# Reciprocal sums of the first attention applied through a diagonal in the transposing product, in an attention and two expert layers on one core

**Profile.** One profiled execution on the slowest core, in us unless ns is written; L12 is line 12 of the kernel. 1 busy time (PEld: TensorE's weight loads), 2 busy tenths in 40 slices (PEclk: granted clock), 3 DMA queues, 4 the chain that ended last, 5 costly groups with the idle time before them and its releaser, 6 DMA issues.

```text
span 2006.9 us, 43153 instructions
## 1 busy us (share of the span) xinstructions
PE 1986.3 (99%) x13501; PEld 1906.0 (95%) x13501; DVE 1479.1 (74%) x3145; ACT 817.7 (41%) x1762; POOL 1431.2 (71%) x1748
## 2 busy tenths in 40 slices
PE   9999999999999999999999999999999999999999
PEld 6999999999989999999889999999999999999998
DVE  8876868756597777777777777777778777777777
ACT  7665656545334333333343333333343333333332
POOL 5545545465589989999967777777797777777774
PEclk9999999999999999999999999999999999999999
DMA  5444434222468888788788666666667666666664
GB/s 154 127 119 116 122 111 117 87 72 82 157 253 297 311 317 299 290 311 313 287 312 320 240 234 257 241 236 261 235 248 271 248 230 266 237 235 259 238 239 160
DMA packets 131988, 446.91 MB, mean 223 GB/s; under 512 B 27936, under 2 KB 61216, under 8 KB 119584
## 3 DMA queue, kind: packets, MB, share of 16 engines
q1 hardware_dynamic: 131584, 445.14, 60.9%
q10 hardware_dynamic: 288, 0.30, 0.0%
HBM read 323.24 MB, written 122.16 MB: 222 GB/s over the span
## 4 chain that ended last, share of the span: by engine, by line
PE 92%; DVE 3%; POOL 3%; issue 1%; DMA 1%; ACT 1%; DVEq 0%; POOLq 0%; ACTq 0%; SPq 0%
PE bank L1100 33%; PE bank L1168 24%; PE bank L1033 10%; PE bank L1229 10%; PE bank L1040 10%; PE bank L1024 2%; PE bank L986 1%; POOL fhl L868 1%; PE bank L998 1%; POOL ehl L860 1%; DMA kept<-fhl 1%; PE bank L982 1%; PE bank L956 0%; DVE fw L1812 0%; PE bank L1186 0%
## 5 line engine op out<-in xcount | busy, mean ns | idle before, releaser
L1100 PE MATMUL bank<-xh,ehl 128*128 128x384 f32 x2688 | 734.4, 336 | 6.2 <-issue 2.6
L1100 PEld LDWEIGHTS bank<-xh,ehl 128*128 128x128 f32 x2688 | 490.0, 188 | 13.1 <-issue 5.3
L1100 PE MATMUL bank<-xl,ehl 128*128 128x384 f32 x1344 | 450.1, 335 | 0.0
L1848 DVE SCALAR_TENSOR_TENSOR z_half<-bank,gate,z_half 128x256 f32<-128x256 f32 (+1 forms) x555 | 317.5, 572 | 53.3 <-PE bank L1168 40.8
L775 POOL TENSOR_TENSOR wl<-stage,wh 128x256 fp32r<-128x256 f32 x256 | 203.8, 817 | 131.8 <-ACT wh L1303 130.6
L1168 PE MATMUL bank<-fhl,accr 128*128 128x256 f32 x2016 | 261.4, 282 | 0.9 <-DVE z_rest L1848 0.7
L1168 PEld LDWEIGHTS bank<-fhl,accr 128*128 128x128 f32 x2016 | 256.4, 190 | 1.5 <-issue 1.4
L1100 PEld LDWEIGHTS bank<-xl,ehl 128*128 128x128 f32 x1344 | 252.7, 188 | 1.2
L1168 PE MATMUL bank<-fhl,gs 128*128 128x256 f32 x1953 | 253.4, 282 | 0.1
L1168 PEld LDWEIGHTS bank<-fhl,gs 128*128 128x128 f32 x1953 | 247.6, 190 | 1.2 <-issue 0.3
L1848 DVE SCALAR_TENSOR_TENSOR z_rest<-bank,gate,z_rest 128x256 f32<-128x256 f32 x366 | 224.4, 613 | 30.2 <-PE bank L1168 29.0
(11 more groups left out here) (155 smaller groups left out, 3794.3 us busy)
## 6 DMA issues: line engine op xcount, KB each, us to landing
ehl<-kept SPq DMA_DIRECT2D x64, 1792.0 KB, 8.9
fhl<-kept SPq DMA_DIRECT2D x64, 1792.0 KB, 7.7
kept<-ehl SPq DMA_DIRECT2D x32, 1792.0 KB, 7.9
kept<-fhl SPq DMA_DIRECT2D x32, 1792.0 KB, 6.6
stage<-in_moe_w_in_dram SPq DMA_DIRECT2D x64, 256.0 KB, 2.5
stage<-in_moe_w_out_dram SPq DMA_DIRECT2D x64, 256.0 KB, 2.6
fw<-in_moe_w_dram SPq DMA_DIRECT2D x32, 512.0 KB, 6.2
ew<-in_moe_w_dram SPq DMA_DIRECT2D x32, 256.0 KB, 2.7
```

The source lines that it names most:

```text
L1100: done = pe.matmul(ps, w[r][:, a, kc, :], x[:, b, kc, :], start=(first and kc == 0 and w is eh and x is xh), stop=(kc == 1 and w is el), s ...
L1848: dve.scalar_tensor_tensor(out=z, in0=ps, scalar=weight, in1=z, op0=ALU.mult, op1=ALU.add).then_inc(q_read, 1)
```

**Old kernel.**

| what | value |
| --- | --- |
| time, median of 3 runs | 2010.18 us (2007.6 to 2011.44) |
| profiled execution: its own time, its span | 2008.64 us, 2006.9 us |
| TensorE busy | 1986.3 us, 99% of the span |
| VectorE, ScalarE, GpSimd busy | 1479.1, 817.7, 1431.2 us |
| granted TensorE clock | 1.00 of full speed in every stretch asked for |
| VectorE busy in the stretch 16 to 24, 24 to 32, 32 to 40 us | 7.59, 7.28, 7.46 us of 8 |
| scalings of the first attention on VectorE (L1649), 8 to 50 us | 15.55 us, 42 operations |
| TensorE waiting at the gate's sums (L1241) for VectorE | 1.8 us in 3 waits: 1.05 in the first unit, 0.36 in each of the next two |
| TensorE's tiles (L1229) waiting for z_sb on VectorE, 540 to 620 us | 0.71 and 0.21 us in the first unit, 0.79 and 0.78 in the next two |
| TensorE waiting for z_rest in the last step (L1168) | 0.7 us, one wait |
| GpSimd, one subtraction of 128 x 256 (L775) | 817 ns |

**Reference program.**

```python
scores = np.where(mask, scale * q @ k.T + bias, -1e9)         # mask: 0 <= i - j < 128
attn = np.exp(scores - scores.max(-1)); attn /= attn.sum(-1) + 1e-9
x = attn @ v                                                  # -> 2304 x 512
r = np.maximum(x @ w_in, 0); x = (r * r) @ w_out              # 2048 hidden
P = np.exp(x @ w_gate - max)                                  # 2304 x 8
for _ in range(8):
    P /= P.sum(1, keepdims=True) + 1e-9; P /= P.sum(0, keepdims=True) + 1e-9; P *= N / E
out = sum(P[:, e:e+1] * (np.maximum(x @ w1[e], 0) @ w2[e]) for e in range(E))
```

**Modification.** The normalization of the first attention is no longer done by VectorE. GpSimd writes for each block two diagonal matrices of the reciprocal sums (`shares`, identity times reciprocal), and TensorE, where it transposed with the identity, multiplies the unnormalized probabilities with these diagonals. Beside it the places of the gate's points, the banks of the last step, the engine of two operand mixtures between the first and second pass, and the order of one operand's low part are changed.

```diff
+        shares = sb("shares", [P, 2, 2, P], fp32, placed["xr"] - KC * S * 2 * 4)
...
-        GATE_TILES = ((0, 1), (0, 4), (2, INSIDE), (1, 1), (1, 4), (3, INSIDE), (2, 1), (2, 4), (3, 0))
+        GATE_TILES = ((0, 1), (0, 3), (0, 5), (2, INSIDE), (1, 5), (3, INSIDE), (2, 5), (4, INSIDE), (3, 5))
...
-        end_ps = [bank[6], bank[7], *bank[0:4]]
+        end_ps = [bank[2], bank[3], bank[6], bank[7], bank[4], bank[5]]
+
+        def second_banks(t, unit):
+
+            if t == 2 and final(unit[0], unit[1], unit[2] + 1):
+                return bank[0], bank[1]
+            return u_ps[t % 2], v_ps[t % 2]
...
+            def shares_of(j):
+
+                nq, _ = span(j % QT)
+                pool.wait_ge(dve_chain, 2 * j + 2)
+                if j > 1:
+                    pool.wait_ge(pT_done, j - 1)
+                pool.tensor_tensor(shares[0:nq, j % 2, :, 0:nq],
+                                   ident[0:nq, 0:nq].unsqueeze(1).to_broadcast([nq, 2, nq]),
+                                   rinv[0:nq, j % 2, :].unsqueeze(2).to_broadcast([nq, 2, nq]),
+                                   ALU.mult).then_inc(norm_done, 1)
+
             def stretch(events, n0, u0):
                 for what, *a in events:
+                    if what == "slot" and u0 == 0 and 0 < a[1] <= STEPS:
+                        shares_of(a[1] - 1)
                     if what == "w" and u0 == 0:
...
             for s in range(UE):
-                if s < 3:
-                    mixture(1, s + 1, xt[1])
+                if s == 0:
+                    mixture(1, 1, xt[1])
                 weights(0, E - 1, s, s == UE - 1)
...
                     for h in range(2):
-                        last = pe.transpose(ps[:, kt, h, 0:nq], prob_of(b, j)[0:nq, h, kt * P:(kt + 1) * P],
-                                            ident[0:nq, 0:nq])
+                        last = pe.matmul(ps[:, kt, h, 0:nq], prob_of(b, j)[0:nq, h, kt * P:(kt + 1) * P],
+                                         shares[0:nq, j % 2, h, 0:nq], start=True, stop=True)
...
-                (at4, atu), (at53, at2) = halves(u_ps[t % 2]), halves(v_ps[t % 2])
+                (at4, atu), (at53, at2) = (halves(z) for z in second_banks(t, unit))
...
                 if k == 0 and t == 2:
-                    wait_alone(pe, q_read, F * 15 + after_read(4, 0))
+                    if final(unit[0], unit[1], s + 1):
+                        pe.wait_ge(raw_done, F * 4 + 8)
+                    else:
+                        wait_alone(pe, q_read, F * 15 + after_read(4, 0))
...
-                if j < 2:
+                if j == 2:
                     pe.wait_ge(q_read, F * 15 - 15 + after_read(4, 1))
-                if j == 2:
-                    pe.wait_ge(raw_done, F * 4 + 4)
...
                 if before:
+                    if b == 0 and j > 2:
+                        dve.wait_ge(norm_done, j - 2)
                     dve.wait_ge(dve_chain, b * (2 * STEPS) + (2 * j - 1))
                     dve.reciprocal(inv, sums).then_inc(dve_chain, 1)
...
-                if before:
+                if before and b:
                     dve.wait_ge(dve_chain, b * (2 * STEPS) + 2 * j)
                     for h in range(2):
                         p = prob_of(b, j - 1)[0:nq, h, columns(b, j - 1)]
...
+            def mixture_of_two(i):
+
+                first, second = slice(2 * NH, 3 * NH), slice(3 * NH, 4 * NH)
+                o, a, b = ((1, x_all[:, 2:4, second], 0), (3, x_all[:, 2:4, first], 1))[i - 2]
+                dve.wait_ge(x_t, 4 + i)
+                dve.tensor_tensor(xt[1][:, o, :, :], a, xt[1][:, b, :, :], ALU.subtract).then_inc(x_t, 1)
+
...
-                later(2)
                 part(0, 2)
                 part(1, 2)
...
-                operands(1)
+                operands(1, 2)
                 later(5, 6)
...
+                if ending and s < 2:
+                    mixture_of_two(s + 2)
```

More of the change, by code:

```diff
@@ L1834, in read @@
                 rest, half = z_rest[p][:, t, :], z_half[p][:, t, :]
-                u, v = u_ps[t % 2], v_ps[t % 2]
+                u, v = second_banks(t, unit)
                 z, ps, tile = ((half[:, UX:DM], u[:, UX:2 * UX], p * TH + TH // 2 + t),
```

**Forecast.** TensorE was taken to bound the kernel, busy 1986.3 of 2006.9 us. First attention 5 us slower, gate points +0.4, expert weights -1.5, xl -1.3, last step -0.7: about 2 us more, so 2012 us, between 2006 and 2017.

**Effect.** Change in run time: +0.49%.

The change makes the kernel slower: 2019.46 us median (2017.93 to 2025.0) against 2010.63 us for the kernel before, a ratio of 1.0049 with a 95% interval of 1.0035 to 1.0063. I had forecast 2012 us. The profiled execution took 2017.93 us, its span is 2016.2 us, 9.3 us over that of before.

What follows compares the result with a forecast made beforehand.

Steps and rivals of the forecast that it cites:

- GpSimd's diagonals mostly fit beside its weight pieces: First attention: GpSimd's making of the diagonals, some 0.8 us a block, was to fit mostly beside its weight pieces.
- The true product against the transpose: First attention: a full-sized true product costs 0.10 us more on 56, half that on 16 small ones: 6.4 us.
- What VectorE's scalings kept from TensorE: First attention: the 15.55 us of scalings kept TensorE waiting only 2.5 us, of which some 1.4 would be saved.
- The rest of the change: Outside the first attention: gate points +0.4 us, expert weights -1.5, low part (xl) -1.3, last step -0.7.
- The waits for GpSimd's expert weights: TensorE's waits for GpSimd's late expert weights, 1.5 us, should all vanish.
- That for the low parts: TensorE's wait for the low part xl, 1.9 us, should lose about 1.3.
- the early second point: First hidden unit: two gate points two tiles apart, less than VectorE's chain needs, add about 2.7 us.
- The rival: A true product costs no more than a transpose and freed VectorE closes every wait: about 2004 us; faster by over 0.2%: 0.13.

**Why the prediction was wrong.**

The change was forecast to add about 2 us, and it added 8.8 in the medians. **The main cause is that GpSimd made the first diagonals too late.** TensorE stood still for 5.5 us at the start of the first attention and 0.8 us more a block later, and its granted clock was 0.73 and 0.63 of full in the two stretches behind. Moving GpSimd's set-up work and its weight pieces behind the first diagonals, and nothing else, brought the end of the first attention from 63.5 to 55.2 us and the median from 2019.46 to 2011.53 us (from 1.0049 to 1.0015 times the kernel before). Of these 8.3 us, 4.6 are the later first product (12.80 against 8.19 us) and 3.7 were lost behind it, mostly to the lowered clock. With filler matmuls in the standstill the clock stayed full and the attention ended at 61.3, 2.2 us sooner, although the first product came later still. The sum over the kernel: the idea without GpSimd's diagonals costs 5.2 us, the diagonals in mended order 0.6, their lateness 8.3, together 14.1, and the rest gives 4.9 back.

Point by point:

- **"GpSimd's diagonals mostly fit beside its weight pieces": this step failed.** It compared amounts of work, 0.8 us a block, and left out the order. One diagonal pair took 0.61 us, and in steady state it did fit: with the order mended the attention ended at 55.2 us, against 54.6 with products but no diagonals at all. But GpSimd worked its list in order. Six bias operations (6.78 us) and three memsets stood before the first diagonals, which were made at 12.04 us from reciprocals ready at 7.5, and a weight piece waiting for its transfer until 13.9 us stood before the second, made at 15.99. The trace of the kernel before had this to read: there the bias operations and memsets ran until 12.15 us and the first weight piece started at 14.03.
- **The true product against the transpose, forecast at 6.4 us: the direction was right, the size was not.** With VectorE out of the way, products instead of transposes moved the attention's end from 44.8 to 54.6 us. Of these 9.8 us, 1.0 lies before the first transpose or product, where TensorE ran slower in one of the two executions. A full group of four went from 0.53 to 0.98 us, or from 0.56 to 1.06 after a pause, so 0.11 to 0.13 each where I had taken 0.10. The transposes' 0.44 us came from the chain of waits, which counts them only from the modelled end of the matmul before; in the timeline that group took 0.52. The tail blocks' group went from 0.39 to 1.03, 0.16 each, where I had taken half of 0.10: with half the columns a product was hardly shorter. The Trainium skill ("TensorE: Matmul & The Clock Gate", section "Terms") gives the transpose mode as four times faster for FP32. Here the ratio of group times was 1.9 for full and 2.7 for small tiles.
- **What VectorE's scalings kept from TensorE, forecast at 1.4 us of the 2.5 in the list of waits: too small.** Leaving the scalings out (39 operations in the trace, not 42), with transposes kept, ended the attention 4.6 us earlier, 3.6 counted from its first transpose. Matmul ends are modelled, so short waits can vanish inside the records; that this is where the rest of the list's 2.5 us went is likely and was not shown.
- **The two errors cancelled.** The product was 8.8 to 9.8 us instead of 6.4 and the freed VectorE 3.6 to 4.6 instead of 1.4, so the net came out at 5.2 us (49.4 to 54.6), against 5 forecast. That this part of the sum fitted is luck. Products instead of transposes, with VectorE still scaling, cost 5.6 us, 6.4 counted from the first transpose. With products in place, freeing VectorE was worth only 0.4 to 1.1 us: TensorE was busy 8.00 of 8 us in each stretch from 8 to 32 us, and the change bought what it could no longer use. So the idea loses 6.3 us even when mended (55.2 against 48.9 us, all else equal).
- **The rest of the change, forecast at -3.1 us: right in sign, a little small.** From the end of the first attention to the end of the span the changed kernel gained 4.9 us in the profiled executions. By the medians the rest alone, with transposes and VectorE's scaling kept, gained nothing clear of noise (ratio 0.9991, 0.9976 to 1.0006), while its times spread over 8 us. The waits for GpSimd's expert weights (1.5 us) were gone, but they are also gone in three kernels whose mixtures are on GpSimd and whose traces hold one of the long VectorE operations told of at the end, so what removed them was not shown. That for the low parts fell from 1.9 to 1.3, less than forecast. At the gate the early second point did wait 2.4 us, as feared, with a granted clock of 0.83 from 570 to 580 us behind it, and the four small waits of the next two units, 2.3 us, went. Putting that point back to its old tile cut it to 1.0. How the remaining gain between second pass and end divides was not tried.
- **The rival** (products as cheap as transposes, 2004 us) is refuted by the 5.6 us above, and by the 0.53 against 0.98 us of a group.

**What to carry to other kernels.**

Before giving an engine a job that another waits for, read what stands ahead of it in its own list, at the first use above all: sum of work says nothing of the first result. Moving work off an engine that is nearly tied pays only if the bounding engine's own work does not grow; measure both moves apart, since their gains do not add. A late start costs twice where it lets TensorE's clock fall. And with one trace a kernel, look at how far the same stage scatters between kernels that share it before reading a small difference.

The better version keeps transposes and VectorE's scaling, takes the rest of the change, puts the gate's points where VectorE's chain has time, and breaks GpSimd's row of subtractions: 2002.76 us in seven executions, ratio 0.9954 (0.9937 to 0.9971) to the kernel before.

**What the runs showed of the hardware.**

One VectorE subtraction of 128 x 256 with both inputs in SBUF, 0.41 us at its shortest, took 4.66 to 7.37 us in the profiled executions of eight of the kernels, one or two times in each. In the kernel with transposes, the rest of the change and late gate points it began at 957.60 us, 0.32 us after the first of nine GpSimd operations on SBUF without a break (seven subtractions and two for the next unit), and ended at 963.79, 0.29 us after the last of them, where GpSimd first paused for a semaphore. All nine hold-ups found end 0.27 to 0.29 us after the end of such a row. The profile of the kernel before shows the same pair of groups interleaved at 961 to 966 us, at 0.68 to 1.00 us an operation of VectorE, so it is a matter of chance or phase. The Trainium skill ("SBUF — State Buffer", section "Who interferes with whom") says that a VectorE instruction with two SBUF inputs contends with a GpSimd instruction that reads SBUF, and that the ports go to one of them exclusively, for its whole instruction. Here VectorE was held for the whole row, not for one instruction. A semaphore wait after each of the first six of the seven subtractions (6.12 us instead of 4.87 for the row) ended it: no operation over 1.8 us in the profiled execution, and seven executions within 2.7 us of each other. The same waits in the kernel before narrowed its times from 2006.86 to 2018.87 us to 2008.22 to 2011.71. What decides whether VectorE gets in without such a gap stays open.

Small float32 products were hardly cheaper: eight records of 64 x 64 took 1.03 us from group to group (1.00 after a pause), eight of 128 x 128 took 0.98 (1.06 after a pause).
